# Moving the rounding of the later weight slots from ScalarE and VectorE to GpSimd

### What does this kernel compute?

```python
def _moe_ref(x, phi, w1, w2):
    ...
    for e in range(E):
        h = np.maximum(slot_input[e] @ w1[e], 0.0)
        slot_out[e] = h @ w2[e]
    slot_out = slot_out.reshape(n_slots, D)          # 32 x 384
    ...                                              # c: softmax over the slots, 3072 x 32
    return (c @ slot_out).astype(np.float32)

def _moe2_ref(x, w_in, w_out):                       # w_in 384 x 2048, w_out 2048 x 384
    h = x @ w_in
    g = h - np.tanh(h)
    return (g @ w_out).astype(np.float32)
```

### Which lines change?

The split of quarters 1 to 3 of the weight slots goes to GpSimd, all three bands of it, with one semaphore in place of two. TensorE makes the h matmul of tile 2 ahead of the last third of the raw quarters' matmuls. The parts of the `w_out` split stand at other places among the tiles on ScalarE and VectorE.

```diff
--- before.py
+++ after.py
@@ -275,8 +275,7 @@
         w_slots_done = sem("w_slots_done")
         w_slots_split = [sem("w_slots_hi_made"), sem("w_slots_hi_again"), sem("w_slots_lo_made")]
         raw_kept = sem("raw_kept")
-        later_high = sem("later_high")
-        later_low = sem("later_low")
+        w_slots_later = sem("w_slots_later")
         w_out_split = [sem("w_out_hi_made"), sem("w_out_lo_made")]
         h_done = sem("h_done")
         tanh_done = sem("tanh_done")
@@ -544,6 +543,15 @@
                 pool.wait_ge(w_slots_split[0], j + 1)
                 pool.tensor_copy(w_slots[2 * SLOTS:3 * SLOTS, j * P:(j + 1) * P],
                                  w_slots[0:SLOTS, j * P:(j + 1) * P].bitcast(F32)).then_inc(w_slots_split[1], 1)
+
+            for n in range(1, QUARTERS):
+                cols = slice(n * 512, (n + 1) * 512)
+                pool.wait_ge(raw_kept, n)
+                pool.tensor_copy(w_slots[0:SLOTS, cols], slots_raw[:, n - 1, :]).then_inc(w_slots_later, 1)
+                pool.tensor_copy(w_slots[2 * SLOTS:3 * SLOTS, cols], slots_raw[:, n - 1, :]).then_inc(w_slots_later, 1)
+                pool.wait_ge(w_slots_later, 3 * n - 1)
+                pool.tensor_tensor(w_slots[SLOTS:2 * SLOTS, cols], slots_raw[:, n - 1, :], w_slots[0:SLOTS, cols].bitcast(F32),
+                                   ALU.subtract).then_inc(w_slots_later, 1)
 
         @block.tensor
         def _(pe):
@@ -901,8 +909,7 @@
                     for part in w_slots_split:
                         pe.wait_ge(part, ft + 1)
                 elif ft % 4 == 0:
-                    pe.wait_ge(later_high, 2 * (ft // 4))
-                    pe.wait_ge(later_low, ft // 4)
+                    pe.wait_ge(w_slots_later, 3 * (ft // 4))
                 if ft == 2:
                     pe.wait_ge(w_slots_split[0], 4)
                     pe.wait_ge(w_slots_split[2], 4)
@@ -968,8 +975,8 @@
             h_tile(0, 0)
             later_slots(1)
             h_tile(0, 1)
+            h_tile(0, 2)
             later_slots(2).then_inc(w_slots_done, 1)
-            h_tile(0, 2)
             with pe.Fori(0, GROUPS - 1) as i:
                 mlp(i, False)
             mlp(GROUPS - 1, True)
@@ -1136,12 +1143,6 @@
                 act.activation(slots_raw[:, n - 1, :], wide_ps[0][SLOTS * n:SLOTS * (n + 1), 0:512],
                                ACT.Copy).then_inc(raw_kept, 1)
 
-            def later_highs(n, again):
-
-                act.wait_ge(raw_kept, n)
-                act.activation(w_slots[2 * SLOTS * again:2 * SLOTS * again + SLOTS, n * 512:(n + 1) * 512],
-                               slots_raw[:, n - 1, :], ACT.Copy).then_inc(later_high, 1)
-
             def hi_part(x):
                 t = slice(x * FT // SPLITS, (x + 1) * FT // SPLITS)
                 act.wait_ge(w_out_loaded[x], 16)
@@ -1170,30 +1171,21 @@
             tanh(0, [1])
             for n in range(1, QUARTERS):
                 keep_raw(n)
-            later_highs(1, 0)
             tanh(0, [2])
-            later_highs(1, 1)
+            hi_part(1)
             tanh(0, [3])
-            hi_part(1)
+            hi_part(2)
             tanh(0, [4])
-            later_highs(2, 0)
-            hi_part(2)
-            tanh(0, [5])
-            later_highs(2, 1)
-            tanh(0, [6])
             hi_part(3)
+            tanh(0, [5, 6])
+            hi_part(4)
             tanh(0, [7])
-            later_highs(3, 0)
-            later_highs(3, 1)
-            tanh(0, [8])
-            hi_part(4)
-            tanh(0, [9, 10])
             hi_part(5)
-            tanh(0, [11, 12])
+            tanh(0, [8, 9])
             hi_part(6)
-            tanh(0, [13])
+            tanh(0, [10])
             hi_part(7)
-            tanh(0, [14, 15])
+            tanh(0, range(11, FT))
             tanh(1, range(3))
             rows_out(0)
             with act.Fori(1, GROUPS - 1) as i:
@@ -1518,19 +1510,13 @@
                 dve.tensor_tensor(g_lo[ft % 4][:, :], g[ft % 2][:, :], g_hi[ft % 4][:, :].bitcast(F32),
                                   ALU.subtract).then_inc(parts_done, 1)
 
-            def later_lows(n):
-                cols = slice(n * 512, (n + 1) * 512)
-                dve.wait_ge(later_high, 2 * n - 1)
-                dve.tensor_tensor(w_slots[SLOTS:2 * SLOTS, cols], slots_raw[:, n - 1, :], w_slots[0:SLOTS, cols].bitcast(F32),
-                                  ALU.subtract).then_inc(later_low, 1)
-
             for ft in range(FT):
                 high(0, ft)
-                if ft % 2 == 0:
-                    lo_part(ft // 2)
+                if ft == 0:
+                    lo_part(0)
                 low(0, ft)
-                if ft % 4 == 1 and ft // 4 + 1 < QUARTERS:
-                    later_lows(ft // 4 + 1)
+                if ft in (1, 2, 4, 5, 7, 8, 10):
+                    lo_part(1 + (1, 2, 4, 5, 7, 8, 10).index(ft))
             with dve.Fori(1, GROUPS) as i:
                 for ft in range(FT):
                     high(i, ft)
```

### What did one profiled run look like?

The page is one execution under the profiler, slowest core; times in us unless marked ns, Lnnn a source line. Parts: engine busy times, 40 slices in busy tenths (PEclk is TensorE's granted clock), DMA queues, the critical chain, the costliest instruction groups (busy, mean ns, idle before and its releaser), DMA issues.

```text
span 533.3 us, 19169 instructions
## 1 busy us (share of the span) xinstructions
PE 491.3 (92%) x8171; PEld 433.2 (81%) x8171; DVE 390.3 (73%) x571; ACT 232.2 (44%) x436; POOL 101.0 (19%) x183
## 2 busy tenths in 40 slices
PE   4779989899989989899997899999999999999997
PEld 3668878788878878877733499999999999999997
DVE  3578878888888888753461599977777777777773
ACT  3146656666665656535330464322322322323222
POOL 6244434444444444400020000000000000000000
PEclk9989999999999999869998999999999999999999
DMA  6766666666676755161799700100100100100101
GB/s 111 127 138 138 146 151 142 147 138 152 150 155 136 162 121 135 40 219 42 257 373 397 277 1 1 61 0 0 59 0 0 59 0 0 59 0 6 53 1 59
DMA packets 122231, 56.17 MB, mean 105 GB/s; under 512 B 102320, under 2 KB 115632, under 8 KB 121776
## 3 DMA queue, kind: packets, MB, share of 16 engines
q1 hardware_dynamic: 122160, 55.11, 39.6%
HBM read 50.38 MB, written 4.72 MB: 103 GB/s over the span
## 4 chain that ended last, share of the span: by engine, by line
PE 77%; ACT 7%; issue 7%; DVE 5%; DMA 3%; DVEq 0%; ACTq 0%
PE far_ps L934 9%; PE far_ps L926 9%; PE far_ps L930 9%; PE turn_ps L553 6%; PE far_ps L620 6%; PE out_ps L704 5%; PE near_ps L582 4%; PE out_ps L934 3%; ACT scores L1041 3%; PE out_ps L930 3%; PE out_ps L926 3%; DMA w_late<-in_moe_w 3%; DVE state L1311 3%; PE turn_ps L662 2%; PE turn_ps L913 2%
## 5 line engine op out<-in xcount | busy, mean ns | idle before, releaser
L926 PE MATMUL far_ps<-w_out_hi,g_hi 128*128 128x384 f32 x288 | 83.7, 341 | 0.3
L934 PE MATMUL far_ps<-w_out_hi,g_lo 128*128 128x384 f32 x288 | 82.4, 337 | 0.0
L930 PE MATMUL far_ps<-w_out_lo,g_hi 128*128 128x384 f32 x288 | 82.0, 335 | 0.0
L1518 DVE TENSOR_TENSOR g_lo<-g,g_hi 128x512 fp32r<-128x512 f32 x96 | 66.4, 692 | 3.0
L1158 ACT ACTIVATE tanh_h<-turn_ps 128x512 f32<-128x512 f32 x48 | 28.7, 599 | 75.2 <-PE turn_ps L913 75.1
L1158 ACT ACTIVATE tanh_h<-near_ps 128x512 f32<-128x512 f32 x48 | 28.8, 599 | 69.1 <-PE near_ps L913 68.6
L934 PEld LDWEIGHTS far_ps<-w_out_hi,g_lo 128*128 128x128 f32 x288 | 54.4, 189 | 3.7
L1041 ACT ACTIVATE scores<-far_ps 16x192 f32<-16x192 f32 (+2 forms) x124 | 49.6, 401 | 13.7 <-PE far_ps L620 12.0
L553 PE MATMUL turn_ps<-ident,raw 128*112 128x128 f32 x288 | 46.2, 301 | 9.6 <-DVE one L1323 5.9
L926 PEld LDWEIGHTS far_ps<-w_out_hi,g_hi 128*128 128x128 f32 x288 | 53.0, 188 | 1.9 <-ACT out_rows L1164 1.6
L930 PEld LDWEIGHTS far_ps<-w_out_lo,g_hi 128*128 128x128 f32 x288 | 52.7, 188 | 0.5 <-DVE w_out_lo L1482 0.2
(11 more groups left out here) (170 smaller groups left out, 888.3 us busy)
## 6 DMA issues: line engine op xcount, KB each, us to landing
w_sb<-in_moe_w SPq DMA_DIRECT2D x48, 256.0 KB, 3.8
w_xt<-in_moe_w SPq DMA_DIRECT2D x4, 1536.0 KB, 9.7
raw<-in_q SPq DMA_DIRECT2D x32, 144.0 KB, 3.0
raw<-in_k SPq DMA_DIRECT2D x32, 144.0 KB, 3.2
raw<-in_f_logit SPq DMA_DIRECT2D x32, 144.0 KB, 3.9
vt<-in_v SPq DMA_DIRECT2D x32, 144.0 KB, 3.7
out_rows_dram<-out_rows SPq DMA_DIRECT2D x24, 192.0 KB, 1.9
w_rows<-in_moe_w SPq DMA_DIRECT2D x2, 1536.0 KB, 15.9
```

The lines of the kernel that those rows point to most:

```text
L926: pe.matmul(o_banks[t][:, 0:DM], g_hi[ft % 4][:, t * P:(t + 1) * P], w_out_hi[:, ft, :], start=(ft == 0), stop=False)
L930: pe.matmul(o_banks[t][:, 0:DM], g_hi[ft % 4][:, t * P:(t + 1) * P], w_out_lo[:, ft, :], start=False, stop=False)
L934: return pe.matmul(o_banks[t][:, 0:DM], g_lo[ft % 4][:, t * P:(t + 1) * P], w_out_hi[:, ft, :], start=False, stop=(ft == FT - 1))
L1518: dve.tensor_tensor(g_lo[ft % 4][:, :], g[ft % 2][:, :], g_hi[ft % 4][:, :].bitcast(F32), ALU.subtract).then_inc(parts_done, 1)
```

### What were the times without the change?

| | |
|---|---|
| median of 3 runs | 540.42 us (535.02 to 545.76) |
| profiled execution, its own time | 535.02 us |
| its span | 533.3 us, mean granted clock 0.98 |
| TensorE matmul busy | 491.3 us (92%) |
| VectorE (DVE) busy | 390.3 us (73%) |
| ScalarE (ACT) busy | 232.2 us (44%) |
| GpSimd (POOL) busy | 101.0 us (19%) |
| TensorE's share of the chain of waits | 77% |

### What was expected?

The prediction took TensorE to set the pace, with nothing on its path shrinking; a longer wait for raw copies and late VectorE roundings summed to 0 to +0.7 us. Predicted 540.6 us, range 535 to 546, mostly the spread of runs.

### Faster or slower?

Slower: a run takes 1.1% more time than it did.

| | before | after |
|---|---|---|
| median of 20 runs each | 538.50 us (532.17 to 546.53) | 541.85 us (536.30 to 548.68) |
| ratio after to before, 95% interval | | 1.0107 (1.0079 to 1.0137) |
| profiled execution, its own time | 535.02 us | 543.97 us |
| its span | 533.3 us | 542.2 us |
| first matmul with `w_in` begins at | 298.76 us | 302.89 us |

The kernel became slower by 1.1%, 5.8 us of 538.5 (4.3 to 7.4 by the interval). Executions fall into a fast and a slow state: the ratio compares fast ones alone, so it gives more than the 3.4 us between the medians, and the traced execution of the kernel after counts as slow, that of the kernel before as fast.

The account below looks back on a forecast made before the run.

Parts of the forecast that it names:

- The other engines need only be in time for TensorE: First group of the last stage, about 40 us: TensorE sets the pace, waiting once, 0.40 us; nothing on the path shrinks.
- GpSimd's work: Split of later quarters on idle GpSimd: 2.5 us a quarter; quarter 1 ready near 307.2 us, ahead of use at 308.04.
- The other way that I named: Slower, chance 0.03: GpSimd at half speed beside busy VectorE, quarter 1 near 309.8 us, TensorE stands about 2 us, 543 us.
- the new order of the first h matmuls: Before tile 3's h matmul: raw copies delayed by one h matmul, 0.2 us; wait grows from 0.40 to about 0.6 us.
- The new places of `lo_part`: VectorE up to tile 8: seven lo_parts, 6.7 us against 6.1; roundings 0.1 to 0.3 us late, half a microsecond lost at most.

### Why was the prediction right in its verdict and wrong in its sum?

I forecast no change, 540.6 us and a sum of 0 to +0.7 us. The median came to 541.85 us, inside the range of 535 to 546, and within 2%. But the kernel is slower beyond the noise, by a ratio of 1.0107 (1.0079 to 1.0137), 4.3 to 7.4 us where I had at most 0.7. That the median lies in the range is luck: the range held because it was as wide as the spread of single runs, and a cost of several us that I had put at nothing fitted into it.

**The main cause** is that GpSimd's nine operations hold up VectorE. In the trace after, VectorE's rounding of g took up to 1.46 us where it takes 0.43, the subtraction for the low part up to 1.65 us where it takes 0.69, the `w_out_lo` part up to 1.41 where it takes 0.95: 3.5 us in four tiles. TensorE waited 0.42 and 2.41 us for rounded values, and the last stage, from the first matmul with `w_in` to the end, grew from 234.5 to 239.3 us, and to 238.2 in a second trace of the same kernel, in which the clock stayed at full. With the whole new schedule but GpSimd's operations left out, the stage took 234.9 us, and the kernel's time was that of before (ratio 0.9995, 0.9928 to 1.0063, which does not touch the change's interval). With nothing moved in the kernel before, and the same kinds of GpSimd operation added with results that nobody reads, the stage took 236.9 us. The one run takes the loss away; the other makes 2.4 us of it out of nothing else.

**"The other engines need only be in time for TensorE" held, but I counted VectorE's time as fixed.** I priced GpSimd's work only by when its result would be ready, and VectorE's by its rows of before, in which GpSimd never runs beside these instructions. This is the step that failed: the sum had GpSimd's effect on VectorE at nothing, and at full clock it was 2.4 us (236.9 - 234.5) with nothing else changed and 3.3 us (238.2 - 234.9) within the change. VectorE was busy 4.86 us of the 5 from 310 to 315 us before, so whatever stretches it reaches TensorE soon. The Trainium skill, page "SBUF — State Buffer", section "Who interferes with whom", states the rule: GpSimd and VectorE share one pair of ports, which one instruction holds to its end while the other blocks, and on VectorE's side this concerns two-port copies and casts, and instructions with two SBUF inputs against a GpSimd instruction that reads SBUF. The traces agree: a cast and a two-input subtraction ended 0.30 and 0.54 us after the GpSimd operation that they met, and the subtraction with one input in PSUM kept its 0.68 us throughout. That this cast is a two-port one, no trace here shows.

**The other way that I named was the wrong wait.** I had feared that a slow GpSimd would bring quarter 1 late and stop TensorE at the h matmul of tile 4. GpSimd was slower than I had estimated, casts of 0.60 to 1.23 us and subtractions of 1.25 to 1.60 us against 0.6 and 1.0 to 1.3; it is held up by VectorE too. Yet the h matmul of tile 4 never waited: quarter 1 was ready 0.8 us ahead of it (311.63 against 312.41 us). What hurt was the other direction, VectorE held up by GpSimd.

**The two small terms had the right size.** I had said that the new order of the first h matmuls costs about 0.2 us: the wait for the raw copies grew from 0.40 to 0.63 us, and with the order put back it was 0.45. The new places of `lo_part` were to cost up to half a microsecond: schedule and order together, without GpSimd, cost 0.3 us. With GpSimd running they seem to cost more: with the old places and the old order VectorE was stretched by 4.2 us and the stage grew by 2.6 us; with the new places and the old order, 3.8 and 3.3 us; with both new, 3.5 and 3.7. Each is one trace, and that the new places leave less room to absorb the stretching is my reading, which no run tests.

**What stays open.** The two traces of the change show 3.7 and 4.8 us in the last stage; the timed runs say 4.3 to 7.4. With the split alone moved to GpSimd the gap is wider, 2.6 us in its trace against 3.0 to 9.5 by its timed runs. The difference between the two traces of the change is the clock, at half behind the 2.4 us wait in one of them and at full in the other. How often it falls in the timed runs, and whether that makes up the rest, no trace here shows.

### What carries over to other kernels?

Work moved to an idle GpSimd isn't free for VectorE: before moving it, look at what VectorE runs at that time. If these are SBUF casts or operations with two SBUF inputs, each one that meets a GpSimd operation can grow by nearly that operation's length (0.43 us by 1.03 beside 1.25 us; in the runs here 8.8 to 10.1 us of GpSimd work stretched VectorE by 3.0 to 4.2 us in all); the subtraction that reads PSUM lost nothing. Spreading the GpSimd work over more tiles did not help: the stage took 238.3 us, against 238.2. And when an engine just behind the one that sets the pace is nearly always busy, as VectorE here with 4.86 us of 5, treat it as on the path, even where the profile shows no wait for it.

### What did the runs show of the hardware that I had not expected?

- VectorE's casts and two-input SBUF subtractions took turns with GpSimd's operations: a 0.43 us cast took 1.46 us beside a GpSimd subtraction of 1.25 us. It goes both ways: a 32x512 GpSimd cast took 0.60 us where it met a VectorE subtraction with a PSUM input, and 1.23 us where a VectorE subtraction of two SBUF inputs had begun before it.
- The collisions repeated to a hundredth: in two executions of the same kernel the three waits were 0.63, 0.42 and 2.41 us, and 0.63, 0.43 and 2.41 us.
- The clock did not: behind the same 2.41 us wait it fell to half for some 3 us in one execution and stayed at full in the other.
